# Expert products of a routed layer: two float32 products, or two triples of float32r products with split weights

## The diff under test

Both products of an expert become sums of three float32r products. For that every operand is split into a rounded part and a remainder.

- Weights: each expert's w1 and w2 are taken as 16 pieces of 128x512 (8 of w1, 8 of w2). ACT casts a piece into w_hi (one buffer for all experts); DVE subtracts it from w_exp and writes the remainder over it: w_lo has the same place in memory as w_exp. PE waits for each piece (w_low).
- Gathered rows: ACT casts them to xg_h, DVE makes the remainder xg_l.
- The first product now has the rows as the stationary operand and the weights moving, 512 columns at a time: hidden units come out as [token, unit]. ACT applies relu to both halves into h_rows, PE turns them (turn_hidden, 8 transposes), ACT casts the turned blocks to h_h and DVE makes h_l.
- The second product has 24 matmuls instead of 8, into one of two halves of tp, which take turns. DVE scales a tile's result at the start of its next round (scale_out), or behind the loops for the last tile; y_all and slots have one more tile at the front for that.
- The loop over experts is written out eight times. The loading by SP waits for the same product as before; w1 and w2 now have a semaphore each.

```diff
             for par in range(2):
                 used = sp.value_load(starts_i[0:1, bass.ds(e2 * 2 + (par - 1), 1)], min_val=1, max_val=SLOTS)
-                sp.wait_ge(y_mm, used)
+                sp.wait_ge(y_mm, used + 1)
...
+            def turn_hidden(s, half):
+                pe.wait_ge(relu_done, s * 2 + (half + 3))
+                for i in range(KD):
+                    at = slice((half * KD + i) * P, (half * KD + i + 1) * P)
+                    last = pe.transpose(mlp_ps[half][:, i * P:(i + 1) * P], h_rows[:, at], ident[:, :])
+                last.then_inc(h_tr, 1)
...
+            for e in range(E):
+                lo = hi
+                hi = pe.value_load(starts_i[0:1, e + 1:e + 2], min_val=1, max_val=SLOTS)
+                with pe.Fori(lo, hi) as s:
+                    pe.wait_ge(xg_low, s + 1)
+                    for half in range(2):
+                        pe.wait_ge(relu_done, s * 2 + (half + 1))
+                        for c in range(KD):
+                            k = half * KD + c
+                            rows_ = slice(c * P, (c + 1) * P)
+                            pe.wait_ge(w_low, PIECES * e + k + 1)
+                            pe.matmul(sc[half][:, :], xg_h[:, rows_], w_hi[:, piece(k)], start=(c == 0), stop=False)
+                            pe.matmul(sc[half][:, :], xg_h[:, rows_], w_lo[:, e % 2, piece(k)], start=False, stop=False)
+                            mm = pe.matmul(sc[half][:, :], xg_l[:, rows_], w_hi[:, piece(k)], start=False, stop=(c == KD - 1))
+                        mm.then_inc(hid_done, 1)
+                    turn_hidden(s, 0)
+                    gathered(s + 1)
+                    turn_hidden(s, 1)
+                    pe.wait_ge(y_done, s + 1)
+                    y_at = tp[:, bass.ds((s % 2) * DM, DM)]
+                    for half in range(2):
+                        pe.wait_ge(h_high, s * 2 + (half + 1))
+                        chunks = range(half * EC // 2, (half + 1) * EC // 2)
+                        for f in chunks:
+                            k = W1_PIECES + f
+                            pe.wait_ge(w_low, PIECES * e + k + 1)
+                            pe.matmul(y_at, h_h[:, f * P:(f + 1) * P], w_hi[:, piece(k)], start=(f == 0), stop=False)
+                            pe.matmul(y_at, h_h[:, f * P:(f + 1) * P], w_lo[:, e % 2, piece(k)], start=False, stop=False)
+                        pe.wait_ge(h_low, s * 2 + (half + 1))
+                        for f in chunks:
+                            mm = pe.matmul(y_at, h_l[:, f * P:(f + 1) * P], w_hi[:, piece(W1_PIECES + f)],
+                                           start=False, stop=(f == EC - 1))
+                    mm.then_inc(y_mm, 1)
...
+            def w_pieces_high(e, lo, hi):          # ACT
+                for k in range(lo, hi):
+                    act.copy(w_hi[:, piece(k)], w_exp[:, e % 2, piece(k)]).then_inc(w_high, 1)
...
+            w1_high(0)
             act.wait_ge(xg_tr, 1)
-            act.copy(xg_t[:, 0:KD * P], tp[:, 0:KD * P]).then_inc(xg_evac, 1)
+            gathered_high()
...
+            for e in range(E):
+                lo = hi
+                hi = act.value_load(starts_i[0:1, e + 1:e + 2], min_val=1, max_val=SLOTS)
+                if e:
+                    w1_high(e)
+                    act.wait_ge(y_mm, lo + 1)
+                w2_high(e)
+                with act.Fori(lo, hi) as s:
+                    for half in range(2):
+                        act.wait_ge(hid_done, s * 2 + (half + 1))
+                        act.activation(h_rows[:, half * DM:(half + 1) * DM], sc[half][:, :], ACT.Relu).then_inc(relu_done, 1)
+                    for half in range(2):
+                        act.wait_ge(h_tr, s * 2 + (half + 1))
+                        act.copy(h_h[:, half * KD * P:(half + 1) * KD * P], mlp_ps[half][:, :]).then_inc(h_high, 1)
+                    act.wait_ge(xg_tr, s + 2)
+                    gathered_high()
...
+            chain.link(dve.memset(slots[:, 0:1, 1], 0.0))
+            dve.memset(tp[:, DM:2 * DM], 0.0).then_inc(y_mm, 1)
             dve.wait_ge(x2_out, 16 * NR)
-            chain.link(dve.memset(y_all[:, E * DM:], 0.0))
+            chain.link(dve.memset(y_all[:, (E + 1) * DM:], 0.0))
...
+            def w_pieces_low(e, lo, hi):
+                for k in range(lo, hi):
+                    dve.wait_ge(w_high, PIECES * e + k + 1)
+                    dve.tensor_tensor(w_lo[:, e % 2, piece(k)], w_exp[:, e % 2, piece(k)], w_hi[:, piece(k)].bitcast(F32),
+                                      ALU.subtract).then_inc(w_low, 1)
+            def gathered_low():
+                dve.tensor_tensor(xg_l[:, :], pv_ps[:, :], xg_h[:, :].bitcast(F32), ALU.subtract).then_inc(xg_low, 1)
+            def scale_out(s):
+                dve.wait_ge(y_mm, s + 1)
+                dve.tensor_scalar(y_all[:, bass.ds(s * DM, DM)], tp[:, bass.ds((s + 1) % 2 * DM, DM)],
+                                  slots[:, bass.ds(s, 1), 1], None, ALU.mult).then_inc(y_done, 1)
+            w_pieces_low(0, 0, W1_PIECES)
+            dve.wait_ge(xg_high, 1)
+            gathered_low()
...
+            for e in range(E):
+                lo = hi
+                hi = dve.value_load(starts_i[0:1, e + 1:e + 2], min_val=1, max_val=SLOTS)
+                w_pieces_low(e, 0 if e else W1_PIECES, PIECES)
+                with dve.Fori(lo, hi) as s:
+                    scale_out(s)
+                    for half in range(2):
+                        dve.wait_ge(h_high, s * 2 + (half + 1))
+                        at = slice(half * KD * P, (half + 1) * KD * P)
+                        dve.tensor_tensor(h_l[:, at], mlp_ps[half][:, :], h_h[:, at].bitcast(F32),
+                                          ALU.subtract).then_inc(h_low, 1)
+                    dve.wait_ge(xg_high, s + 2)
+                    gathered_low()
+            scale_out(hi)
```

More of the change, by code:

```diff
@@ L175, in attention_moe_program @@
         bounds_ready, ids_ready = sem("bounds_ready"), sem("ids_ready")
[L176 to L179, removed]
+        xg_in, xg_tr, xg_high, xg_low = sem("xg_in"), sem("xg_tr"), sem("xg_high"), sem("xg_low")
+        w1_in, w2_in = [sem("w1_in0"), sem("w1_in1")], [sem("w2_in0"), sem("w2_in1")]
+        w_high, w_low = sem("w_high"), sem("w_low")
+        hid_done, relu_done, h_tr, h_high, h_low, y_mm, y_done = (
+            sem("hid_done"), sem("relu_done"), sem("h_tr"), sem("h_high"), sem("h_low"), sem("y_mm"), sem("y_done"))
         out_done = sem("out_done")
@@ L327, in attention_moe_program, with piece @@
         LEFT = END - START - TB * (B - 1)
+        W1_PIECES, W2_PIECES = 2 * KD, EC
+        PIECES = W1_PIECES + W2_PIECES
+        def piece(k):
+            if k < W1_PIECES:
+                half, c = divmod(k, KD)
+                return slice(c * F + half * DM, c * F + (half + 1) * DM)
+            f = k - W1_PIECES
+            return slice(KD * F + f * DM, KD * F + (f + 1) * DM)
         block = ctx.enter_context(nc.Block())
@@ L734, in _ @@
             gathered(0)
             pe.wait_ge(bounds_ready, 1)
[L736 to L763, removed]
@@ L946, in _, with w1_high, w2_high, gathered_high @@
             softmax(1)
+            def w_pieces_high(e, lo, hi):
+                for k in range(lo, hi):
+                    act.copy(w_hi[:, piece(k)], w_exp[:, e % 2, piece(k)]).then_inc(w_high, 1)
+            def w1_high(e):
+                act.wait_ge(w1_in[e % 2], 16 * (e // 2 + 1))
+                w_pieces_high(e, 0, W1_PIECES)
+            def w2_high(e):
+                act.wait_ge(w2_in[e % 2], 16 * (e // 2 + 1))
+                w_pieces_high(e, W1_PIECES, PIECES)
+            def gathered_high():
+                act.copy(xg_h[:, :], pv_ps[:, :]).then_inc(xg_high, 1)
+            w1_high(0)
             act.wait_ge(xg_tr, 1)
-            act.copy(xg_t[:, 0:KD * P], tp[:, 0:KD * P]).then_inc(xg_evac, 1)
+            gathered_high()
+            act.copy(act_tick[:, 1:2], act_tick[:, 0:1]).then_inc(relu_done, 2)
             act.wait_ge(bounds_ready, 1)
[L951 to L958, removed]
-                act.copy(xg_t[:, bass.ds((s + 1) % 2 * (KD * P), KD * P)], tp[:, 0:KD * P]).then_inc(xg_evac, 1)
+            hi = 0
+            for e in range(E):
[14 more added lines that the diff above has]
+                    gathered_high()
         @block.vector
@@ L1252, in _ @@
             dve.wait_ge(table_done, 2)
[L1253 to L1256 removed]
+            chain.link(dve.tensor_scalar(slots[:, 1:, 0], prep_ps[:, 0:SLOTS], NOBODY, None, ALU.add))
@@ L1276, in _ @@
-            with dve.Fori(total, SLOTS + 1) as s:
-                dve.wait_ge(y_done, s + 1)
+            def w_pieces_low(e, lo, hi):
[5 more added lines that the diff above has]
+                dve.tensor_tensor(xg_l[:, :], pv_ps[:, :], xg_h[:, :].bitcast(F32), ALU.subtract).then_inc(xg_low, 1)
```

51 lines of the change are left out of this document (26 added, 25 removed).

## The program it belongs to

```
x  = top-32 attention over q, k, v           # 4 batches, 8 heads, 576 rows, 64 wide -> (2304, 512)
x  = elu(x @ w_in) @ w_out                   # 512 -> 2048 -> 512
xn = x / norm(x);  en = expert_emb / norm(expert_emb)
logits = xn @ en.T / tau                     # 8 experts
e      = argmax(logits, axis=1)              # one expert per token
gate   = softmax(logits)[e]
for e in range(8):                           # w1[e] is 512 x 1024, w2[e] is 1024 x 512
    h = maximum(x[mask] @ w1[e], 0)
    out[mask] = gate[mask] * (h @ w2[e])
```

## The kernel as it stood

| | us |
|---|---|
| median of 3 runs | 1334.95 |
| lowest and highest | 1334.29, 1337.43 |
| the profiled execution | 1331.87 |
| its span, first to last instruction | 1330.1 |

### Profiler output for the unedited kernel

The page is one execution under the profiler, slowest core; times in us unless marked ns, Lnnn a source line. Parts: engine busy times, 40 slices in busy tenths (PEclk is TensorE's granted clock), DMA queues, the critical chain, the costliest instruction groups (busy, mean ns, idle before and its releaser), DMA issues. The chain is left out here.

```text
span 1330.1 us, 24362 instructions
## 1 busy us (share of the span) xinstructions
PE 1194.0 (90%) x7753; PEld 924.7 (70%) x7754; DVE 809.8 (61%) x3203; ACT 634.7 (48%) x1531; POOL 562.4 (42%) x748
## 2 busy tenths in 40 slices
PE   4566899999999999999999998989957999999996
PEld 2344776787687778678777867878746767777773
DVE  4888999888679979759997975961333011010110
ACT  4666675675567667557766755743310000000000
POOL 3778666555446645536664544640001111111111
PEclk9867899999989989989999998999978999999998
DMA  7310011100001110001110000000600444435100
GB/s 234 76 42 6 6 36 32 31 14 11 14 15 43 23 35 14 7 25 23 23 45 22 6 6 26 1 1 17 248 26 24 165 164 156 160 123 195 34 32 21
DMA packets 80590, 72.66 MB, mean 55 GB/s; under 512 B 60758, under 2 KB 60758, under 8 KB 79968
## 3 DMA queue, kind: packets, MB, share of 16 engines
q1 hardware_dynamic: 74096, 56.13, 13.5%
q0 software_dynamic: 3760, 10.49, 2.4%
q10 hardware_dynamic: 2624, 4.72, 1.0%
HBM read 61.88 MB, written 11.27 MB: 55 GB/s over the span
## 5 line engine op out<-in xcount | busy, mean ns | idle before, releaser
L479 POOL TENSOR_TENSOR probs<-scores,probs 128x576 f32<-128x576 f32 x144 | 203.7, 1414 | 246.8 <-ACT probs L804 246.5
L642 PE MATMUL mlp<-g,wout 128*128 128x320 f32 (+1 forms) x1024 | 276.0, 412 | 0.0
L1011 DVE MAX8 top<-larger_of 128x8 f32<-128x288 f32 x576 | 246.0, 448 | 1.4
L642 PEld LDWEIGHTS mlp<-g,wout 128*128 128x128 f32 x1024 | 186.8, 191 | 62.4 <-issue 18.5
L1020 DVE MATCH_REPLACE8 larger_of<-top,larger_of 128x288 f32<-128x288 f32 x432 | 189.1, 443 | 0.0
L633 PE MATMUL mlp<-x_h,win_h 128*128 128x256 f32 (+1 forms) x512 | 166.0, 324 | 11.3 <-DVE g L1127 10.9
L750 PEld LDWEIGHTS sc<-xg_t,w_exp 128*128 128x128 f32 x1344 | 154.7, 193 | 11.3 <-issue 11.3
L750 PE MATMUL sc<-xg_t,w_exp 128*128 x1344 | 155.0, 277 | 1.3 <-ACT act_tick L951 1.3
L633 PE MATMUL mlp<-x_l,win_h 128*128 128x256 f32 (+1 forms) x512 | 154.7, 302 | 0.0
L633 PE MATMUL mlp<-x_h,win_l 128*128 128x256 f32 (+1 forms) x512 | 154.6, 302 | 0.0
L438 POOL TENSOR_TENSOR smaller_of<-scores 128x288 int32<-128x288 int32 x144 | 114.8, 797 | 78.4 <-ACT scores L797 50.4
(11 more groups left out here) (171 smaller groups left out, 1674.0 us busy)
## 6 DMA issues: line engine op xcount, KB each, us to landing
w_exp<-in_moe_w SPq DMA_DIRECT2D x16, 2048.0 KB, 13.9
raw_q<-in_q SPq DMA_DIRECT2D x64, 64.0 KB, 2.1
raw_k<-in_k SPq DMA_DIRECT2D x32, 128.0 KB, 2.3
vals<-in_v SPq DMA_DIRECT2D x32, 128.0 KB, 2.4
g<-in_moe_w_in SPq DMA_DIRECT2D x4, 1024.0 KB, 5.2
wout<-in_moe_w_out SPq DMA_DIRECT2D x1, 4096.0 KB, 14.3
x_rows<-g ACTq DMA_DIRECT2D x12, 256.0 KB, 2.0
x_rows<-g ACTq DMA_DIRECT2D x8, 192.0 KB, 2.1
```

The source lines that it names most:

```text
L479: pool.tensor_tensor(pr, scores[:, T % NSC, :], pr, ALU.subtract).then_inc(mask_done, 1)
L642: mm = pe.matmul(mlp_ps[bank_][:, 0:NB[blk]], wout[:, c, i * P:(i + 1) * P], g[:, c * NB[blk]:(c + 1) * NB[blk]], start=(c == 0), stop=(c ...
L1011: ins = dve.max(ranks(T, half, 8 * r, 8 * r + 8), folds(T, half))
```

## Forecast, written ahead of the run

PE alone was taken to bound the expert stage, with 21 beats of 14.45 us. Beat -43.7, changes of expert +2 and start +8.6 make -33.1 us on a median of 1334.95: 1302 us, range 1288 to 1318.

## Measured

The edit saved 2.3% of the run time.

The changed kernel takes 1305.24 us in the median of 4 runs (1303.39 to 1305.57); the kernel before, on the same chip, 1335.81 (1334.29 to 1337.43). The ratio is 0.9768, with a 95% interval of 0.9751 to 0.9785: 30.6 us faster. The forecast was 1302 and -33.1, in a range of 1288 to 1318. The profiled execution took 1305.16 us with a span of 1303.4.

The account below looks back on a forecast made before the run.

Parts of the forecast that it names:

- What bounds the kernel: Expert stage: PE alone is the bound, in 21 tiles with a beat of 14.45 us each.
- The matmuls: Both products: 48 float32r matmuls of 512 columns a tile at 0.228 us each, 10.9 us.
- The float32 rate: Rival, both products: matmuls take 0.2147 us apiece, gain 56.9, total 1289 us; chance 8%.
- The turn in the middle: Between a tile's two products: transposes, relu and cast cost 1.43 us where it was 0.44.
- The change of expert: At 7 changes between experts: ACT and DVE splitting slips 0.3 us each, 2 us lost.
- The rival with 20%: At changes of expert: splitting without overlap makes the relu 1.4 us late, 9.8 lost instead of 2, 1310 us; chance 20%.
- The start: Start of the expert stage: PE waits for DVE's zeros and remainders, 8.6 us lost.
- the two small memsets: Start of the stage: they fall into 1.75 us of idle time or add up to 0.65; 0.3 taken.
- "no difference" for the first tile: First tile of the stage: slowed by the clock as before, 8.82 against 7.14 us, so no difference counted.
- The rival with 4%: Whole expert stage: PE's new waits lower the clock; a quarter of each tile at the lower level gives 1366 us; chance 4%.

Follow-up runs that it names:

- a4: The changed kernel with only 8 of 512 columns of each weight piece split for experts 1 to 7; 1304.82 us, ratio 0.977.
- a3: The changed kernel with one more DVE subtraction, result unused, ahead of each weight piece of experts 1 to 7; 1390.95 us in a single run.
- m1: The changed kernel with PE turning the first half before the first product ends, the second half inside the second product; 1304.06 us, ratio 0.9779.
- s1: The changed kernel with DVE making the first expert's w1 remainders before it waits for the routing table; 1299.4 us, ratio 0.9753.
- s3: s1 with the zeros of y_all written by ACT, behind its w1 casts, in place of DVE; 1295.67 us, ratio 0.9702.
- s2: s1 with the zeros of y_all written by POOL in place of DVE; 1301.55 us, ratio 0.9767.
- best: The changed kernel with the edits of s2 and m1 together; 1301.64 us, ratio 0.9769.
- a2: The changed kernel without the matmuls with w_lo, the splitting kept whole; 1256.5 us in a single run.

## Afterwards

### Why the prediction came out as it did

- **What bounds the kernel.** Right: 21 beats of PE alone at a clock of 1.00. a4 and a3 show it from both sides.
- **The matmuls.** 0.228 predicted, 0.2265 measured (1051.42 to 1056.87 is 24 of them, 0.227). The extra 11 to 13 ns of 256 and 320 columns are 13 at 512. The float32 rate, a rival with 8%, is out. The Trainium skill ("TensorE: Matmul & The Clock Gate", back-to-back issue gap) would have had 0.216; the measurement decides, and it says 10 ns more for float32r here.
- **The turn in the middle.** The term that was mis-sized. Predicted 1.43, measured 1.52, and 0.14 more in the second product. It shows in two places. From the end of ACT's cast (1045.60) to PE's first matmul it is 0.24, where the sum had 0.17 (1.26 to 1.43). And the first float32r matmul takes 0.33 to the next (1045.84 to 1046.17), not 0.228. In m1 the same matmul behind transposes takes 0.32 without any wait of PE's, so this 0.1 belongs to the step from transposes to float32r matmuls and not to the wait for ACT; its cause is open. The sum had no term for it. So the beat is 1.52 + 5.58 + 5.45 = 12.55, not 12.37; the gain is 1.90 a tile, not 2.08, and 39.9 us, not 43.7. These 3.8 us are nearly all of the miss in what the stage itself gained.
- **The change of expert.** 2 us predicted, none found. The DVE step was right (0.60 a piece, 0.61 in a row of nine); ACT's casts start 0.52 apart, not 0.51. Both margins held: ACT had 0.48 us to spare where 0.37 was put, DVE 1.5 where 0.4 was put. The loss of 2 us was a guess that something slips, and nothing did. The rival with 20%, that the splitting bounds the change, is false, though near: m1 shows that 0.7 us less is too little. On the DVE piece the Trainium skill's figure ("VectorE: DVE Perf Modes", the TRN2 errata) of 691 ns agrees with the 685 of a single one, but not with what a row of them costs.

ACT at a later change, with the starts of 8 casts 0.52 apart (4.28 for all 8):

```profile
1071.93 4.28 ACT L985 CAST w_hi<-w_exp 128x512 fp32r<-128x512 f32 x8
1076.72 1.66 ACT L985 CAST w_hi<-w_exp 128x512 fp32r<-128x512 f32 x3 [0.52 <-PE tp L797]
```

and DVE there, 9 pieces in 5.51:

```profile
1072.89 5.51 DVE L1331 TENSOR_TENSOR w_lo<-w_exp,w_hi 128x512 fp32r<-128x512 f32 x9
```

- **The start.** 8.6 predicted; 9.1 found, once the 3.1 us of the part before are taken off the 12.24. The order of steps was right, each with its own size. The miss is in the two small memsets: they were to lie in the idle 1.75 us, but 1.80 us of it stand behind them (1010.84), and the zeros begin 0.4 later than put. And "no difference" for the first tile wasn't quite so: its beat is 14.93, 2.4 above the others, where it was 1.7 above before. That is how long PE works at 0.50 before the clock rises: some 3.0 us before and 4.8 here. It isn't of the new instructions, since the same ones have 2.8 us at 0.50 in s1 and 5.9 in s3. Why it differs is open; for the forecast the 0.7 is chance.
- **The clock.** The rival with 4% is false: 1.00 from 1030 on, in spite of the short waits in each tile. It names something that exists, though: behind the waits of 5.8 us in a3 the clock was at 0.50.

In sum: -39.9 + 0 + 9.1 + 0.7 = -30.1, against -30.6 in the medians. The error of the beat (3.8) and that of the start (1.2) went one way, that of the change of expert (2) the other; the forecast of 1302 owes part of its nearness to that luck.

### What to carry to other kernels

When a beat repeats many times, work out every step between engines and between kinds of matmul in it; 0.18 us in each of 21 beats, a longer handoff and a slower first matmul, was the largest error here. Work that an engine does for a later stage is free only behind a certain length of the other engine's work: find how much of that length is left before you shorten it or ask for a result earlier. And when a stage's first instruction waits for a long line of jobs on one engine, look for jobs in it whose data were ready long before, and for an engine that can take them without holding up the first. To see what such a move gives, count from the last event that both kernels share (here gather_ids): what lay ahead of it moved by more than the edit was worth.

### What the runs showed of the hardware that was not expected

- A POOL memset of 8704 columns held a DVE tensor_scalar until its own end, 6.99 us instead of 0.18 in s2 and 7.00 in best, while a DVE tensor_tensor ahead of it took its 0.18 beside the same memset (985.91 in s2). An ACT copy of that size (7.44) beside the routing's DVE work held nothing. In the kernel before and in the changed one, the DVE memset of y_all starts only behind the end of POOL's gather (0.29 us behind it before, 1006.98 and 1005.53 + 1.16; 1.03 behind it after), which may be the same thing; that wasn't tried.
- At a clock of 1.00 a float32r matmul costs 11 ns above its columns at 256, 13 at 320 and 13 at 512, where a float32 pass of 512 costs 1.4 (0.2147). At 0.50 nothing stands on top: in s3 ten of them start 0.427 apart (1015.43 to 1019.27), which is 512 columns at 1.2 GHz. Why is open.
- Four transposes of 128x128 cost 0.44 us between float32 matmuls (the kernel before) and 0.47 between float32r ones (m1), most of the difference from a first matmul that takes 0.32 instead of 0.227.
- A wait of PE of 5.8 us (a3) brought the granted clock to 0.50. Waits of 2.3 us (a2) did so at one change and not at another. The short waits of the changed kernel never did.
